# Order of the lead of a software-pipelined recurrence, and filler products ahead of its first solve

### Which function is being tuned?

```python
state = np.zeros((B, H, D, D), dtype=np.float32)          # B, H, S, D = 4, 8, 768, 40
for t in range(S):
    y[:, :, t] = np.einsum('bhd,bhde->bhe', rt, state)
    Sa = np.einsum('bhde,bhe->bhd', state, at)
    state_decay = state * wt[:, :, None, :] - np.einsum('bhd,bhe->bhde', Sa, bt)
    state = state_decay + np.einsum('bhd,bhe->bhde', vt, kt)
# then, on x of shape (3072, 320):
x = (1.0 / (1.0 + np.exp(-(x @ w_gate))) * (x @ w_val)) @ w_out
x = np.maximum(np.maximum(x @ w1, x @ w2), x @ w3) @ w_out2
```

### What does the change do?

It reorders the LEAD lists of the four engines and the first loads of the DMA queue, and puts forty products into the PE stream ahead of the first solve products: `keep_warm(4)` after each of ten waits for a further six counts of the solve on VectorE. `keep_warm` multiplies a constant tile into a PSUM bank that nothing reads at that time.

```diff
--- before.py
+++ after.py
@@ -67,27 +67,27 @@
 }
 LEAD = {
     "PE": """
-    kb.0.0 kb.0.1 ga.0.0 ga.0.1 ga.0.2 ga.0.3 ga.0.4 ga.0.5 kb.0.2 ga.1.0 ga.1.1 ga.1.2 ga.1.3 ga.1.4 ga.1.5 vx.0.0
-    ga.2.0 kb.1.0 kb.1.1 kb.1.2 ga.2.1 ga.2.2 ga.2.3 ga.2.4 ga.2.5 ga.3.0 ga.3.1 kb.2.0 kb.2.1 ga.3.2 ga.3.3 ga.3.4
-    vx.0.1 ga.3.5 kb.2.2 vx.0.2 t1.0.0 t1.0.1 low.0.0 kb.3.0 t2.0.0 kb.3.1 kb.3.2 low.0.1 t1.0.2 low.0.2 inc.0.0
-    t2.0.1 inc.0.1 t2.0.2 inc.0.2
+    kb.0.0 ga.0.0 ga.0.1 ga.0.2 ga.0.3 kb.0.1 ga.0.4 ga.0.5 kb.0.2 ga.1.0 ga.1.1 ga.1.2 ga.1.3 ga.1.4 vx.0.0 ga.1.5
+    kb.1.0 kb.1.1 kb.1.2 kb.2.0 ga.2.0 ga.2.1 ga.2.2 vx.0.1 ga.2.3 ga.2.4 ga.2.5 kb.2.1 ga.3.0 ga.3.1 kb.2.2 ga.3.2
+    kb.3.0 ga.3.3 ga.3.4 ga.3.5 vx.0.2 kb.3.1 t1.0.0 t1.0.1 low.0.0 t1.0.2 t2.0.0 inc.0.0 low.0.1 kb.3.2 t2.0.1
+    low.0.2 inc.0.1 t2.0.2 inc.0.2
     """,
     "DVE": """
-    scan.0.0 scan.0.1 decay.0.0 scale_kb.0.0 scale_kb.0.1 scale_a.0.0 scan.1.0 scan.1.1 mask_a.0.0 mask_a.0.1
+    scan.0.0 scan.0.1 decay.0.0 scale_kb.0.0 scale_a.0.0 scale_kb.0.1 scan.1.0 mask_a.0.0 scan.1.1 mask_a.0.1
     decay.1.0 mask_a.0.2 mask_a.0.3 scan.2.0 mask_a.0.4 mask_a.0.5 scan.2.1 mask_a.1.0 mask_a.1.1 decay.2.0
-    mask_a.1.2 mask_a.1.3 mask_a.1.4 scan.3.0 mask_a.1.5 scan.3.1 lab.0.0 decay.3.0 solve.0.0 mask_a.2.0 solve.0.1
-    mask_a.2.1 solve.0.2 mask_a.2.2 solve.0.3 mask_a.2.3 mask_a.2.4 solve.0.4 mask_a.2.5 solve.0.5 mask_a.3.0
-    solve.0.6 mask_a.3.1 solve.0.7 mask_a.3.2 solve.0.8 mask_a.3.3 solve.0.9 mask_a.3.4 mask_a.3.5 inv.0.0 lab.2.0
-    scan.4.0 scan.4.1 scale_kb.4.0 decay.4.0 next.0.0 next.0.1 scale_kb.4.1 scale_a.4.0 next.0.2
+    mask_a.1.2 mask_a.1.3 mask_a.1.4 scan.3.0 mask_a.1.5 scan.3.1 lab.0.0 decay.3.0 mask_a.2.0 solve.0.0 mask_a.2.1
+    solve.0.1 mask_a.2.2 solve.0.2 mask_a.2.3 solve.0.3 mask_a.2.4 solve.0.4 mask_a.2.5 solve.0.5 mask_a.3.0
+    solve.0.6 mask_a.3.1 solve.0.7 mask_a.3.2 solve.0.8 mask_a.3.3 mask_a.3.4 solve.0.9 mask_a.3.5 inv.0.0 lab.2.0
+    scan.4.0 scan.4.1 decay.4.0 next.0.0 scale_kb.4.0 next.0.1 scale_kb.4.1 scale_a.4.0 next.0.2
     """,
     "ACT": """
-    kb.0.0 am.0.0 am.0.1 am.0.2 kb.0.1 am.1.0 dm.0.0 am.1.1 lab.0.5 am.1.2 lab.1.5 am.2.0 am.2.1 kb.0.2 kb.1.0
-    kb.1.1 am.2.2 am.3.0 lab.2.5 b.0.0 kb.1.2 kb.2.0 am.3.1 am.3.2 b.0.1 dm.0.1 kb.2.1 lab.3.5 u1.0.0 low.0.0
-    kb.2.2 kb.3.0 kb.3.1 u1.0.1 b.0.2 u1.0.2 low.0.1 u2.0.0 u2.0.1 low.0.2 u2.0.2 am.4.0 dm.0.2 kb.3.2 am.4.1
+    am.0.0 kb.0.0 am.0.1 kb.0.1 am.0.2 am.1.0 am.1.1 am.1.2 lab.0.5 b.0.0 kb.0.2 kb.1.0 lab.1.5 kb.1.1 kb.1.2
+    am.2.0 am.2.1 am.2.2 b.0.1 am.3.0 kb.2.0 lab.2.5 kb.2.1 am.3.1 am.3.2 kb.2.2 b.0.2 kb.3.0 lab.3.5 u1.0.0
+    low.0.0 u2.0.0 dm.0.0 u1.0.1 low.0.1 kb.3.1 u1.0.2 u2.0.1 dm.0.1 low.0.2 u2.0.2 am.4.0 dm.0.2 kb.3.2 am.4.1
     """,
     "POOL": """
-    scale_kb.1.0 lab.0.0 scale_a.1.0 scale_kb.1.1 lab.0.1 lab.0.2 lab.0.3 lab.0.4 lab.1.0 lab.1.1 scale_kb.2.0
-    lab.1.2 lab.1.3 lab.1.4 scale_a.2.0 scale_kb.2.1 scale_kb.3.0 scale_a.3.0 lab.2.0 scale_kb.3.1 lab.2.1 lab.2.2
+    scale_kb.1.0 lab.0.0 scale_a.1.0 scale_kb.1.1 lab.0.1 lab.0.2 lab.0.3 lab.0.4 scale_kb.2.0 lab.1.0 lab.1.1
+    lab.1.2 lab.1.3 lab.1.4 scale_a.2.0 scale_kb.2.1 scale_kb.3.0 scale_a.3.0 lab.2.0 lab.2.1 lab.2.2 scale_kb.3.1
     lab.2.3 lab.2.4 lab.3.0 lab.3.1 lab.3.2 lab.3.3 lab.3.4 solve.2.0
     """,
 }
@@ -357,20 +357,20 @@
             load_kb(1)
             load_a(1)
             load_w(2)
-            load_rm(0, 0)
-            load_a(2)
             load_kb(2)
             load_w(3)
+            load_a(2)
             load_v(0)
             load_kb(3)
+            load_w(4)
+            load_a(3)
+            load_rm(0, 0)
             load_v(1)
-            load_a(3)
-            load_w(4)
             load_v(2)
+            load_a(4)
+            load_kb(4)
             load_rm(0, 1)
-            load_kb(4)
             load_r(1)
-            load_a(4)
             for k in range(PAIRS):
                 turn(k)
             sp.wait_ge(kbt_done, 2 * PAIRS)
@@ -515,6 +515,10 @@
 
             def solve_first_ready(k, g):
                 n = 3 * k + g
+                if n == 0:
+                    for s in range(6, N_SOLVE, 6):
+                        pe.wait_ge(solve_0, s)
+                        keep_warm(4)
                 if g == 0 and k % 2 == 0:
                     pe.wait_ge(invt_done, k // 2 + 1)
                 pe.wait_ge(b_kept, n + 1)
```

### What did one profiled run look like?

One profiled execution on the slowest core, in us unless ns is written; L12 is line 12 of the kernel. 1 busy time (PEld: TensorE's weight loads), 2 busy tenths in 40 slices (PEclk: granted clock), 3 DMA queues, 4 the chain that ended last, 5 costly groups with the idle time before them and its releaser, 6 DMA issues. The chain is left out here.

```text
span 1080.6 us, 21623 instructions
## 1 busy us (share of the span) xinstructions
PE 1005.4 (93%) x8760; PEld 848.7 (79%) x8760; DVE 513.1 (47%) x789; ACT 417.8 (39%) x960; POOL 264.0 (24%) x452
## 2 busy tenths in 40 slices
PE   6557999999999977999999999999989999999998
PEld 4546888888887866888888888888867888888886
DVE  7795787778644325633233332323235443342332
ACT  3234887787856644422222222222233122121111
POOL 5548888888875000000000000000000000000000
PEclk8555999999989998999999999999998999999999
DMA  8335566565413246300003000000003000000000
GB/s 212 79 79 125 125 149 150 123 148 139 95 47 101 69 129 198 100 1 30 1 1 86 1 1 1 0 0 0 0 0 106 8 25 25 1 25 25 0 24 24
DMA packets 53248, 66.23 MB, mean 61 GB/s; under 512 B 19944, under 2 KB 40680, under 8 KB 53160
## 3 DMA queue, kind: packets, MB, share of 16 engines
q1 hardware_dynamic: 53160, 65.00, 23.9%
HBM read 57.12 MB, written 7.86 MB: 60 GB/s over the span
## 5 line engine op out<-in xcount | busy, mean ns | idle before, releaser
L1255 DVE TENSOR_TENSOR hid<-gate,gbank 128x512 f32<-128x512 f32 x72 | 49.5, 687 | 203.5 <-ACT gate L1201 203.5
L986 PE MATMUL mbank<-x_hi,w_hi 128*128 128x512 f32 x324 | 127.5, 393 | 6.7 <-DVE w_lo L1440 6.7
L1201 ACT ACTIVATE gate<-gbank 128x512 f32<-128x512 f32 x72 | 43.1, 598 | 225.9 <-PE gbank L986 225.9
L986 PE MATMUL mbank<-x_hi,w_lo 128*128 128x512 f32 x324 | 126.8, 391 | 0.0
L409 POOL TENSOR_TENSOR lab<-lab,inv_step 128x30 f32<-128x30 f32 (+9 forms) x150 | 102.7, 684 | 11.8
L401 POOL TENSOR_TENSOR inv_step<-lab 128x30 f32<-128x30 f32 (+9 forms) x150 | 89.6, 597 | 25.2 <-DVE lab L772 13.8
L1457 DVE TENSOR_TENSOR hid<-hid,mbank 128x512 f32<-128x512 f32 x72 | 49.4, 687 | 96.9 <-PE mbank L986 93.8
L638 PE MATMUL bank<-a_m,lent_w 120*128 120x192 f32 (+1 forms) x288 | 66.9, 388 | 28.9 <-DVE ak L755 14.4
L986 PE MATMUL gbank<-x_hi,g_hi 128*128 128x512 f32 x216 | 84.8, 393 | 8.0 <-DVE v_lo L1235 8.0
L986 PE MATMUL mbank<-x_lo,w_hi 128*128 128x512 f32 x216 | 85.1, 394 | 0.0
L1156 PE MATMUL gbank<-h_hi,o_hi 128*128 128x512 f32 x216 | 84.1, 390 | 1.0 <-DVE h_lo L1261 1.0
(11 more groups left out here) (136 smaller groups left out, 2076.5 us busy)
## 6 DMA issues: line engine op xcount, KB each, us to landing
lent_w<-kb_in SPq DMA_DIRECT2D x12, 720.0 KB, 7.3
r_m<-rm_in SPq DMA_DIRECT2D x24, 360.0 KB, 3.8
lent_x<-w_in SPq DMA_DIRECT2D x10, 742.5 KB, 6.9
a_t<-a_in SPq DMA_DIRECT2D x12, 360.0 KB, 5.1
r_t<-r_in SPq DMA_DIRECT2D x11, 360.0 KB, 7.4
vu_rows<-v_in SPq DMA_DIRECT2D x24, 160.0 KB, 6.4
out<-o_sb SPq DMA_DIRECT2D x6, 640.0 KB, 3.2
x<-y_t SPq DMA_DIRECT2D x48, 60.0 KB, 3.2
```

The costliest lines, as they stand in the source:

```text
L986: last = mm(out, w, x, start=n == 0, stop=n == len(seq) - 1)
L1201: nc.scalar.activation(gate[:, m % 2, :], p_gate[m % 2][:, :], ACT.Sigmoid).then_inc(gate_done, 1)
L1255: nc.vector.tensor_tensor(hid[:, m % 2, :], gate[:, m % 2, :], p_val[m % 2][:, :], op=ALU.mult).then_inc(hid_done, 1)
```

### How long did it take before?

| | |
|---|---|
| median of 3 runs | 1082.71 us (1080.66 to 1083.99) |
| profiled execution: time, span | 1082.71 us, 1080.6 us |
| TensorE busy | 1005.4 us (93%) |
| VectorE, ScalarE, GpSimd busy | 513.1, 417.8, 264.0 us |
| mean granted clock of TensorE | 0.949 of full speed |

### What was predicted before the run?

In the first 110 us no engine was taken to bound the kernel alone; from 120 us on TensorE does. The terms +7 - 7 - 3.5 summed to about -3.5 us, giving 1079 us, range 1069 to 1088 us.

### What happened to the run time?

The kernel now needs 0.84% more time.

The changed kernel took 1090.53 us (median of 6 runs, 1088.27 to 1094.21), against 1082.01 us before; the ratio is 1.0084, with a 95% interval of 1.0059 to 1.0108. The profiled execution has a span of 1087.9 us against 1080.6 us.

A forecast was written before the change was run, and what follows sets the result against it.

The forecast's parts named there:

- The end of the solve stays within 2 us: Triangular solve on VectorE, ending just before the transpose at 79.16 us: end moves at most 2 us, perhaps later.
- About 9 us of filler, mostly not hidden, 7 us lost: Forty filler products on TensorE from 79 us: first solve products start at 88 us against 81.34 us, 7 us lost.
- Behind the filler TensorE runs at full clock, which gives back 7 us up to 100 us: TensorE in 80 to 100 us: 14.27 us of busy time halve at full clock, giving back about 7 us.
- The stretch from 102 to 109 us gives 3.5 us: TensorE from 102 to 109 us, before at the lower clock level: full clock gives back 3.5 us.
- What is won in the lead stays: From 120 us on TensorE is the bound, so time won before that stays in the total; no size of its own.
- The other side: Behind the filler, clock falls again in gaps waiting for ScalarE's copies; nothing given back, 1089 us; slower given 20%.

### Why was the prediction wrong?

Of the terms used here, the chain is TensorE's work from the first solve products of pair 0 to the `vx` products of pair 1, the first products of the next pair, with ScalarE's copies in between. Start times are those of single profiles, which can differ by up to 2 us for the same work.

The forecast was 1079 us, slightly faster; the kernel takes 1090.53 us, a ratio of 1.0084 (1.0059 to 1.0108). The main cause is the block of forty filler products, which stands wholly behind the end of the solve that it was to wait alongside. It takes 9.85 us, from 82.15 to 92 us, while the inverse that the solve products need is ready at 81.94 us. The two halves of the change, tried apart, say the same: the filler alone in the kernel before gave 1090.12 us (1.0075), the new order without filler 1080.22 us (0.9983). With twenty products in place of forty it was 1084.29 us.

- **"The end of the solve stays within 2 us."** Right: its transpose starts at 80.02 us against 79.16 us.
- **"About 9 us of filler, mostly not hidden, 7 us lost."** The mechanism was right, the size too small: 9.85 us of filler behind a start 0.8 us later than that of the solve products before, so these came 10.6 us later (91.93 against 81.34 us). The estimate let the filler begin at 79 us; a group of `vx` products (78.93 us) and a transpose of pair 3 (81.16 us, after a wait of 1.15 us for ScalarE's copy) still stood ahead of it.
- **"Behind the filler TensorE runs at full clock, which gives back 7 us up to 100 us."** This is the step that failed, and twice over. First, the clock did not stay up, although TensorE was never idle for longer than 1.43 us in the chain: the granted clock was 0.75 in 92 to 97 us and 0.50 from 97 to 112 us. Compared with the new order alone, the chain of solve products, copies and state updates became 0.79 us shorter (16.79 against 17.58 us). Second, a kept clock is worth less than half of the forecast: with extra filler exactly at the idle places the clock held at 1.00 and the chain took 14.64 us, 2.9 us less than the 17.58 us at the lower level, in a kernel of 1086.28 us. Halving a stretch's busy time assumes that products are all that the path holds and that each of them halves. Here the 24 solve products go from 1.01 to 0.62 us, and a wait of about 0.9 us for a copy by ScalarE stands between groups at either clock.
- **"The stretch from 102 to 109 us gives 3.5 us."** It gives next to nothing, and in the change the clock was still at half there. The stretch was also counted too long: in the kernel before the granted clock was 0.67 in 106 to 108 us and 1.00 from 108 us. With the clock at 1.00, with filler in the idle places too, the `vx` products of the second group of heads came 9.35 us after those of the first, against 9.38 us in the change, where it was at half until about 115 us: the time went into waits for ScalarE's masked copies of `a`. Over all kernels the distance was 8.83 to 9.44 us at full clock and 9.06 to 9.84 us otherwise.
- **"What is won in the lead stays."** Only up to a point. The loss stayed: in the change TensorE is 6.5 us late at the second `vx` (118.10 against 111.60 us) and 6.1 us late at the dense layers. Time taken back from that loss stayed too: with twenty filler products in place of forty `vx` of pair 1 came 4.1 us sooner and the whole was 6.2 us shorter. A further gain is cut off: with the forty products out, and thirty others ahead of the solve products and nineteen in the chain, only where TensorE waits anyway, the lead was 3.0 us shorter than with the new order alone, and at the second inverse 0.5 us were left, since VectorE waited 2.46 us for GpSimd's solve. The time was 1082.62 us (ratio 0.9997 to 1.0035), no gain over before.
- **What was left out of the sum.** The new order itself shortens the chain by 3.3 us at an unchanged clock (17.58 against 20.84 us), it seems by taking two of three transposes of pair 3 out of it; that is most of the drop from 20.84 us before to 16.79 us with the change. Reading that drop as the clock's work would have been the natural mistake, and the run with the new order alone prevents it.
- **The other side.** The prediction named this way to a slower time, the clock lost again in the chain's gaps, at 1089 us, and gave 20% to slower. It deserved more. That its 1089 us lies so near the 1090.53 us is partly luck: it priced the filler's delay at 7 us in place of 10.6 and left out the 3.3 us that the new order gives back. The trace of before already had TensorE at half clock in 80 to 100 us while busy for 14.27 of 20 us; a faster clock makes the same products shorter and the idle share larger.

The sum with measured terms, by the profiles: +9.85 us filler, +0.8 us later arrival, -3.3 us from the new order, -0.8 us from the clock makes +6.5 us at `vx` of pair 1 (108.72 against 102.18 us). The span is 7.3 us longer and the median 8.5 us. The 0.8 us of the later arrival are less than what single profiles differ by, and the difference of 1 to 2 us between the three totals is not settled; the dense layers, whose code is the same, take 669.0 us in the new order alone and 671.3 us with twenty filler products.

The Trainium skill says in TensorE: Matmul & The Clock Gate, Part 1, that "the default state is throttled, and activity releases the throttle". The trace agrees for the rise: the forty products took 9.85 us, and the solve products behind them 0.62 us. The Trainium skill also advises, in the section "Why this matters for your kernels" of the same page, against long idle gaps between bursts of products. Here the clock fell in a chain with no gap above 1.43 us; TensorE was busy for 2.20 of the 5 us from 92 to 97 us, in which it fell. The longest gap did not tell here whether the clock would be kept.

### What carries over to other kernels?

Filler that keeps a clock up is free only in idle time: put it ahead of a wait that is known to be longer than the filler, and check in the trace of before when the engine arrives at that wait. Even there it has to buy something: here the best placement left the time as it was before (1082.62 against 1081.58 us), behind the new order without any filler (1080.22 us). In an in-order stream a wait that is already satisfied turns filler into delay, product for product. Price a faster clock by the path from hand-over to hand-over, not by halving the busy time, and look for the next chain (here GpSimd's solve) that caps what the stretch can give.

### What did the runs show of the hardware?

- The same forty products took 9.85, 9.84, 10.44 and 11.44 us in four kernels, and twenty took 6.90 us: a block with the same work differs by up to 1.6 us in length. The granted clock says why: by its means (0.63 in 80 to 82 us, 0.66 in 86 to 88 us) it rose about 2.1 us after the block's start in the shortest and about 5.4 us after it in the longest, an estimate.
- After the filler's end the granted clock fell after about 2.5 us in two kernels (0.63 in 94 to 96 us in the change) and after about 4.8 us in a third (0.78 in 92 to 94 us with twenty products); in the change and in the third TensorE was busy for 1.04 to 1.08 of every 2 us until then.
- With three or four 512-column products (0.82 to 1.04 us) in each of six idle places the granted clock stayed at 1.00 from 90 to 120 us in one kernel. In another, with the same six fillings behind a lead that had held 1.00 from 64 us on, it was 0.50 from 84 to 87 us. What decides between the two, no run shows.
- At full clock the 24 small solve products took 0.62 us and at half 1.01 us, not twice as long, while the state update went from 1.07 to 1.92 us.
